# A gated delta rule and two MLPs on one core: split weights of the first MLP stored to DRAM and reloaded as pairs

## What was changed

At m = 0 the first MLP's weights are split as before, and each pair (high and low part, 768 KB) is also stored to a DRAM scratch. For m = 1 to 5 a pair is loaded from there into a ring of four pairs, in one transfer, and ScalarE and GpSimd do no split. A load waits until `project` of the pair that had the slot is done. In the second block (m = 5) the load of f + 2 is issued in this way; the second MLP's weights are split there once into tiles of their own (12, the other four go into the ring at m = 6).

```diff
+        wpair = [sb(f"wpair{i}", [128, 2, 2 * DM], fp32r) for i in range(RING)]
+        whi = [w[:, 0, :] for w in wpair]
+        wlo = [w[:, 1, :] for w in wpair]
+        wsplit = nc.dram_tensor("wsplit", (NF * 128, 4 * DM), fp32).ap()
...
+        def load_pair(e, F):
+
+            f = F % NF
+            e.wait_ge(pr_mm, F - RING + 1)
+            if F < NF + RING:
+                e.wait_ge(pair_st[F % RING], 16 * (NF // RING))
+            elif F < 2 * NF:
+                e.wait_ge(pair_st[f % RING], 16 * (f // RING + 1))
+            e.dma_start(wpair[F % RING][:, :, :].rearrange("p a c -> p (a c)").bitcast(fp32),
+                        wsplit[f * 128:f * 128 + 128, :]).then_inc(pair_ld[F % RING], 16)
...
+            def store_pair(L):
+                e.wait_ge(wlo_sb, L + 1)
+                e.dma_start(wsplit[L * 128:L * 128 + 128, :],
+                            wpair[L % RING][:, :, :].rearrange("p a c -> p (a c)").bitcast(fp32))\
+                    .then_inc(pair_st[L % RING], 16)
...
-                    load_w(NF * (g - 1) + 2 * s + 2)
-                    load_w(NF * (g - 1) + 2 * s + 3)
-            load_w(5 * NF + 2)
+                    for F in (NF * (g - 1) + 2 * s + 2, NF * (g - 1) + 2 * s + 3):
+                        if F < NF:
+                            store_pair(F - 2)
+                            load_w(F)
+                        else:
+                            if F < NF + 2:
+                                store_pair(F - 2)
+                            load_pair(e, F)
+            load_w(NF)
+            load_w(NF + 1)
...
             def split_w(L):
-
-
+                if L >= RING:
+                    e.wait_ge(pr_mm, L - RING + 1)
+                    e.wait_ge(pair_st[L % RING], 16 * (L // RING))
                 e.wait_ge(raw_ld[L % 2], 16 * (L // 2 + 1))
...
-                    split_w(L0 + 2 * s + 2)
+                    if F0 + 2 * s + 2 < NF:
+                        split_w(2 * s + 2)
...
         @block.sync
         def _(e):
             for m in (MT0, NG):
                 for f in range(NF):
+                    if m == MT0 and f + 2 < NF:
+                        load_pair(e, NF * m + f + 2)
                     L = new_split(m, f)
-                    if L is not None:
-                        e.wait_ge(wlo_sb, L - 1)
-                        w, n = weights_of(L)
+                    if L is not None and L + 2 < 2 * NF:
+                        e.wait_ge(wlo_sb, L + 1)
+                        w, n = weights_of(L + 2)
                         e.dma_start(wraw[L % 2][:, :], w[n * 128:n * 128 + 128, :]).then_inc(raw_ld[L % 2], 16)
```

More of the change, by code:

```diff
@@ L56, in gated_delta_then_two_mlps @@
         wraw = [sb(f"wraw{i}", [128, 2 * DM]) for i in range(2)]
-        whi = [sb(f"whi{i}", [128, 2 * DM], fp32r) for i in range(RING)]
-        wlo = [sb(f"wlo{i}", [128, 2 * DM], fp32r) for i in range(RING)]
+        wpair = [sb(f"wpair{i}", [128, 2, 2 * DM], fp32r) for i in range(RING)]
+        whi = [w[:, 0, :] for w in wpair]
+        wlo = [w[:, 1, :] for w in wpair]
+        wsplit = nc.dram_tensor("wsplit", (NF * 128, 4 * DM), fp32).ap()
         ua = [sb(f"ua{i}", [128, TT]) for i in range(2)]
@@ L122, in gated_delta_then_two_mlps @@
         raw_ld = sems("raw_ld", 2)
+        pair_st, pair_ld = sems("pair_st", RING), sems("pair_ld", RING)
         gram_mm, gram_sb = sem("gram_mm"), sem("gram_sb")
@@ L132, in gated_delta_then_two_mlps @@
         whi_sb, wlo_sb = sem("whi_sb"), sem("wlo_sb")
-        h_mm, u12_sb, ghi_sb, glo_sb, acc_mm, acc_sb = (
-            sem(x) for x in ("h_mm", "u12_sb", "ghi_sb", "glo_sb", "acc_mm", "acc_sb"))
+        h_mm, u12_sb, ghi_sb, glo_sb, pr_mm, acc_sb = (
+            sem(x) for x in ("h_mm", "u12_sb", "ghi_sb", "glo_sb", "pr_mm", "acc_sb"))
         xs_hi, xs_lo, out_st = sem("xs_hi"), sem("xs_lo"), sem("out_st")
@@ L142, in weights_of, with pair_loads @@
         def weights_of(L):
-            return (w_mlp1, L % NF) if L < 6 * NF else (w_mlp2, L % NF)
-        W_ALL = 7 * NF
+            return (w_mlp1, L) if L < NF else (w_mlp2, L - NF)
+        def load_pair(e, F):
[7 more added lines that the diff above has]
+                        wsplit[f * 128:f * 128 + 128, :]).then_inc(pair_ld[F % RING], 16)
+        def pair_loads(F):
+            return 16 * ((F - NF) // RING + 1)
         FULL = list(range(KC))
@@ L323, in transpose_y, with hidden @@
                 q_free[0] = (xt_lo, t + 1)
-            def hidden(tile, f, L):
+            def hidden(tile, f):
                 F = NF * tile + f
-                e.wait_ge(wlo_sb, L + 1)
+                if F < NF:
+                    e.wait_ge(wlo_sb, F + 1)
+                else:
+                    e.wait_ge(pair_ld[F % RING], pair_loads(F))
                 if f == 0:
@@ L353, in project @@
                     m = e.matmul(ybank[k][:, :], wh[:, c], glo[F % 2][:, :], start=False, stop=f == NF - 1)
-                if f == NF - 1 and parts[-1] == KC - 1:
-                    m.then_inc(acc_mm, 1)
+                if parts[-1] == KC - 1:
+                    m.then_inc(pr_mm, 1)
             e.wait_ge(con_ld, 32)
@@ L399, in _ @@
                 ahead, tile = g + 1 < NG, g - 1
-                L0 = NF * (g - 1)
                 for s in range(SL):
@@ L403, in _ @@
                     if s == 0:
-                        hidden(tile, 0, L0)
+                        hidden(tile, 0)
                         if ahead:
@@ L411, in _ @@
                     if s:
-                        hidden(tile, 2 * s, L0 + 2 * s)
+                        hidden(tile, 2 * s)
                     cross_a(t, R)
                     if s == 0:
-                        hidden(tile, 1, L0 + 1)
+                        hidden(tile, 1)
                     else:
@@ L430, in _ @@
                     else:
-                        hidden(tile, 2 * s + 1, L0 + 2 * s + 1)
+                        hidden(tile, 2 * s + 1)
                     output_and_state(t, MT[t % 2], P, R)
@@ L501, in read_out @@
             def read_out(tile):
-                e.wait_ge(acc_mm, tile + 1)
+                e.wait_ge(pr_mm, NF * (tile + 1))
                 for k in range(KC):
@@ L530, in _ @@
             for g in range(1, NG):
-                ahead, F0, L0 = g + 1 < NG, NF * (g - 1), NF * (g - 1)
+                ahead, F0 = g + 1 < NG, NF * (g - 1)
                 for s in range(SL):
@@ L554, in _ @@
                         gate(F0 + 2 * s + 1)
-                    split_w(L0 + 2 * s + 3)
+                    if F0 + 2 * s + 3 < NF:
+                        split_w(2 * s + 3)
                     if s == 1 and ahead:
@@ L857, in _ @@
             for g in range(1, NG):
-                ahead, L0 = g + 1 < NG, NF * (g - 1)
+                ahead, F0 = g + 1 < NG, NF * (g - 1)
                 for s in range(SL):
@@ L864, in _ @@
                         zero_tb()
-                    split_w(L0 + 2 * s + 2)
+                    if F0 + 2 * s + 2 < NF:
+                        split_w(2 * s + 2)
                     if t + 1 < NT:
                         scale_v(t + 1)
-                    split_w(L0 + 2 * s + 3)
+                    if F0 + 2 * s + 3 < NF:
+                        split_w(2 * s + 3)
         chain_ctx.close()
-        whi += [sb(f"whi{i}", [128, 2 * DM], fp32r) for i in range(RING, NF)]
-        wlo += [sb(f"wlo{i}", [128, 2 * DM], fp32r) for i in range(RING, NF)]
+        OWN = NF - RING
+        w2hi = [sb(f"w2hi{i}", [128, 2 * DM], fp32r) for i in range(OWN)] + [whi[f % RING] for f in range(OWN, NF)]
+        w2lo = [sb(f"w2lo{i}", [128, 2 * DM], fp32r) for i in range(OWN)] + [wlo[f % RING] for f in range(OWN, NF)]
         ua += [sb(f"ua{i}", [128, TT]) for i in range(2, 4)]
@@ L881, in gated_delta_then_two_mlps @@
         MT0, M1 = NG - 1, 2 * NG
-        LAST1, LEAD = 5 * NF, 3
         def new_split(m, f):
-            L = NF * m + f + LEAD
-            return L if m <= NG and L < W_ALL else None
+            L = NF + f if m == MT0 else NF + OWN + f
+            return L if (m == MT0 and f < OWN) or (m == NG and f < RING) else None
         block = ctx.enter_context(nc.Block())
@@ L908, in hidden @@
                 F = NF * m + f
-                if m <= NG:
-                    e.wait_ge(wlo_sb, F + 1)
+                wh, wl = (whi[f % RING], wlo[f % RING]) if m == MT0 else (w2hi[f], w2lo[f])
+                if m == MT0:
+                    e.wait_ge(pair_ld[F % RING], pair_loads(F))
+                elif m == NG:
+                    e.wait_ge(wlo_sb, NF + f + 1)
                 if f == 0:
@@ L918, in hidden @@
                     c = slice(128 * k, 128 * k + 128)
-                    e.matmul(hbanks[f % 4][:, :], whi[f][:, c], xhi[x][:, k, :], start=k == 0, stop=False)
-                    e.matmul(hbanks[f % 4][:, :], whi[f][:, c], xlo[x][:, k, :], start=False, stop=False)
-                    mm = e.matmul(hbanks[f % 4][:, :], wlo[f][:, c], xhi[x][:, k, :], start=False, stop=k == KC - 1)
```

(22 more changed lines are left out.)

## What the kernel has to compute

```python
# B, H, S, D = 4, 8, 768, 48; 3072 tokens, d_model 384, d_ff 2048, all fp32
k_n = k / (norm(k) + 1e-6)
for t in range(S):                       # a recurrence over 768 tokens
    y[:, :, t] = q[:, :, t] @ state
    v_old = state @ k_n[:, :, t]
    state = state + beta * outer(k_n[:, :, t], v[:, :, t] - v_old)
x = y reshaped to (3072, 384)
h = x @ w_in                             # first MLP
g = where(h >= 1, h, where(h <= -1, 0, (h + 1) ** 2 / 4))
x = g @ w_out
h = x @ w2_in                            # second MLP
out = (h * clip(h + 3, 0, 6) / 6) @ w2_out
```

## The kernel as it stood

| what | value |
|---|---|
| measured time, median of three | 1197.79 us |
| the profiled execution: its own time, and its span | 1199.86 us, 1198.0 us |
| TensorE, VectorE, ScalarE, GpSimd busy | 91%, 75%, 37%, 24% |
| 270 to 380 us (recurrence with the first MLP) | TensorE busy 99.23 of 110 us, VectorE 104.60, ScalarE 42.75, GpSimd 32.07 |
| 600 to 690 us (last group of the recurrence, no inversion) | TensorE 84.21 of 90 us, VectorE 67.31 |
| 850 to 1190 us (second MLP, weights kept) | TensorE 340.00 of 340 us with 1501 matmuls, VectorE 159.45, GpSimd 1.81 |
| first `hidden` matmul and first one of the second block | 114.6 us, 731.8 us |
| granted TensorE clock, 270 to 380 and 850 to 1190 us | 0.97, 1.00 |

### Its profile

How to read it: one execution, slowest core, us unless ns; L and a number is a source line. 1 busy time by engine, 2 the same in 40 slices (tenths; PEclk the granted TensorE clock), 3 DMA queues, 4 the chain that set the end, 5 groups by cost and what they waited for, 6 DMA issues and landing times. The chain is left out here.

```text
span 1198.0 us, 22173 instructions
## 1 busy us (share of the span) xinstructions
PE 1089.0 (91%) x9424; PEld 858.1 (72%) x9424; DVE 903.0 (75%) x1512; ACT 444.2 (37%) x962; POOL 287.9 (24%) x194
## 2 busy tenths in 40 slices
PE   5069989898998899898989999999999999999998
PEld 5057766576666676676667776788888888888886
DVE  7989799979998899879996677998644444445443
ACT  3032433443443433343334445454332323332322
POOL 2521322323323322243223334445200000000000
PEclk7555999999999989899999999999999999999999
DMA  6014212412242222222222213233000000000000
GB/s 251 0 54 160 80 61 96 164 51 77 92 150 74 85 84 85 105 88 84 90 77 85 97 54 94 91 95 103 27 27 1 27 1 27 1 27 1 27 1 26
DMA packets 29922, 84.46 MB, mean 70 GB/s; under 512 B 4096, under 2 KB 4224, under 8 KB 29824
## 3 DMA queue, kind: packets, MB, share of 16 engines
q1 hardware_dynamic: 29824, 83.05, 20.5%
HBM read 78.32 MB, written 4.72 MB: 69 GB/s over the span
## 5 line engine op out<-in xcount | busy, mean ns | idle before, releaser
L837 POOL TENSOR_TENSOR wlo<-wraw,whi 128x768 fp32r<-128x768 f32 x82 | 158.0, 1927 | 413.5 <-ACT whi L494 413.5
L1007 DVE SCALAR_TENSOR_TENSOR gf<-ua,ub 128x512 f32<-128x512 f32 x96 | 68.1, 709 | 179.7 <-ACT ub L964 179.7
L347 PE MATMUL ybank<-ghi,whi 128*128 128x512 f32 x240 | 110.4, 460 | 28.6 <-DVE ghi L711 28.3
L931 PE MATMUL ybank<-ghi,whi 128*128 128x512 f32 x336 | 131.1, 390 | 2.0 <-DVE ghi L1010 2.0
L932 PE MATMUL ybank<-ghi,wlo 128*128 128x512 f32 x336 | 130.8, 389 | 0.0
L1012 DVE TENSOR_TENSOR glo<-gf,ghi 128x512 fp32r<-128x512 f32 x112 | 109.8, 981 | 3.9
L333 PE MATMUL hbank<-xhi,whi 128*128 128x512 f32 x240 | 106.2, 442 | 0.9 <-DVE xlo L697 0.9
L498 ACT ACTIVATE ua<-hbank 128x512 f32<-128x512 f32 x80 | 47.2, 590 | 142.0 <-PE hbank L335 142.0
L348 PE MATMUL ybank<-ghi,wlo 128*128 128x512 f32 x240 | 97.8, 408 | 0.0
L334 PE MATMUL hbank<-xlo,whi 128*128 128x512 f32 x240 | 97.3, 405 | 0.0
L335 PE MATMUL hbank<-xhi,wlo 128*128 128x512 f32 x240 | 97.0, 404 | 0.0
(11 more groups left out here) (156 smaller groups left out, 2397.0 us busy)
## 6 DMA issues: line engine op xcount, KB each, us to landing
wraw<-w_mlp SPq DMA_DIRECT2D x112, 384.0 KB, 3.0
kc<-chain_in SPq DMA_DIRECT2D x48, 448.0 KB, 4.1
kblk<-k_block SPq DMA_DIRECT2D x6, 768.0 KB, 7.0
out_t<-x SPq DMA_DIRECT2D x6, 768.0 KB, 3.2
kg<-gram_in SPq DMA_DIRECT2D x16, 256.0 KB, 5.0
x<-gram_in SPq DMA_DIRECT2D x2, 768.0 KB, 6.0
x<-chain_in SPq DMA_DIRECT2D x1, 1024.0 KB, 13.8
x<-gram_in SPq DMA_DIRECT2D x1, 512.0 KB, 11.6
```

What stands on the lines that cost most here:

```text
L347: e.matmul(ybank[k][:, :], wh[:, c], ghi[F % 2][:, :], start=f == 0, stop=False)
L837: e.tensor_tensor(wlo[L % RING][:, :], wraw[L % 2][:, :], whi[L % RING][:, :].bitcast(fp32), ALU.subtract).then_inc(wlo_sb, 1)
L931: e.matmul(ybank[k][:, :], whi[f][:, c], ghi[f % 4][:, :], start=f == 0, stop=False)
```

## On the chip

The kernel now needs 2.6% less time.

The changed kernel takes 1166.64 us (1166.33 to 1167.52, four runs) against 1198.19 us (1197.49 to 1198.78) for the kernel before in the same session: a ratio of 0.9743, 95% interval 0.9732 to 0.9755, so 31.6 us less. The spans of the two profiled executions are 1165.1 and 1198.0 us, 32.9 us apart. The forecast was 1184.8 us with a range of 1168 to 1196, so the gain is more than twice the 13 us foreseen.

A forecast was written before the change was run, and what follows sets the result against it. It took VectorE's gate operations, lengthened by GpSimd's subtraction, as what TensorE waits for in the recurrence. From 1197.8 us, 18 less in the recurrence and 5 more for the reloads at m = 5 gave 1184.8 us, range 1168 to 1196.

The forecast's parts named there:

- what bounds the kernel and why: Recurrence: TensorE's largest wait is for VectorE's gate, 18.7 us over 42 gates; GpSimd's 1.9 us subtraction lengthens the gate operations.
- the give-back at m = 5: Second block: a reload of 4.8 us against 4.1 us for one f costs 14 x 0.35 = 5 us.
- the size of the gain in the recurrence: Four of the five groups sharing the recurrence, 64 gates: 18 us less, since not all the waits return.
- VectorE's relief: Gate in four groups of the recurrence: VectorE gets back 0.30 + 0.24 = 0.54 us a gate, 35 us in all.
- TensorE's waits for the gate, 29 us: Four groups of the recurrence: TensorE's waits for the gate are worth 64 x 0.45 = 29 us, not all returning.
- The first group (m = 0): First group of the recurrence: as before, since its added stores have slack; no gain or loss counted.

## Looking back

### Why the prediction was wrong

**The main cause.** GpSimd's subtraction of the low weight parts (128 x 768, 1.9 us, twice in a chunk of the recurrence) made VectorE stand still, and VectorE, 90 to 91% busy in the groups that carry an inversion, set their pace. Without it these groups went from 126 or 127 us to 114 or 116, and VectorE's busy time in each from 114 to 116 us to 95. It was shown from both sides: with copy and subtraction put back on scratch tiles the changed kernel took 1207.3 us, and the kernel before with its subtraction cut to 8 columns took 1164.0 us. With only the copies on ScalarE put back it took 1164.2 us, so they had no share.

**Right: what bounds the kernel and why.** The prediction said that the largest wait of TensorE was for the gate on VectorE, that the gate's operations were long because GpSimd's subtraction ran beside them, and that the change would free them. Cast and tensor-tensor went from 728 and 935 ns to 431 and 691, the numbers it had taken from the stretch in which GpSimd rests (428 and 693).

**Right: the give-back at m = 5.** It set a reload of 4.8 us against the 4.1 us of one f and got 5 us for 14 loads. Measured: 4.5 us in the median and up to 6.0, and m = 5 went from 65.1 to 71.2 us, 6.1 longer (70 to 74 us in other runs with the same reload). With half of each reload left out the load took 3.1 us, m = 5 took 66.0 us and the kernel 1160.0 us.

**Wrong: the size of the gain in the recurrence.** The prediction took 18 us; from the first `hidden` matmul to m = 5 the changed kernel is 617.5 - 578.6 = 38.9 us shorter. Three steps failed; the first two carry the miss.

1. VectorE's relief was counted on the gate alone, 0.54 us a gate or 8.6 us a group. It was 20 us a group (114.85 to 94.83 us busy). The inversion's operations were stretched by the subtraction as well: 630 to 339 ns and 425 to 356 ns, 31 of each in a group, are 31 x (0.291 + 0.069) = 11.2 us a group. The gate's first operation (799 to 693 ns) was left out too, 16 x 0.106 = 1.7 us. With the 8.6 these make 21.5 us, near the 20 measured.
2. TensorE's waits for the gate, 29 us, were read as a ceiling, and then cut to 18 without a sum that gives 18. They were no ceiling. The gain also shows in TensorE's busy time: in the second group (m = 1) the length fell by 11.3 us, of which idle time was 7.3 (11.1 to 3.8 us) and busy time 4.0 (114.58 to 110.60), for the same matmuls. An estimate from the granted clock of this group (0.98 before, 0.99 after) is 0.02 x 125.7 - 0.01 x 114.4 = 1.4 us of the 4.0; behind a wait of 3.6 us, at the lower level of the clock, a matmul took 0.63 us against 0.39. What makes up the rest no run shows.
3. The first group (m = 0) was put down as unchanged. It got 5.3 us shorter, all in its last chunk, where the two splits for the next group had stood.

A better bound was there to be read in the profile before. The last group of the recurrence has the splits but no inversion, and takes 109.5 us against 126 or 127 for the three before it: that is how fast TensorE goes when VectorE has time to spare. It also has 144 matmuls fewer (1146 against 1290), so the 16 to 18 us between them are too much. TensorE is busy 8.8 us less there (105.76 against 114.58), so the bound lies between 109.5 and 118.3 us, a gain of 7 to 18 us a group. In the changed kernel the same 144 matmuls make a difference of 4.6 us (110.60 against 106.02), which puts the bound at 114.1 us; the groups came to 114.4 to 115.7. The last group says also where nothing was to be had: the subtraction went from there too and VectorE was busy 10.6 us less, but it went from 109.5 to 110.7 us. Counting 11 to 12 us for each of the three groups, 5 for the end of the first, nothing for the last and 6 against for m = 5 gives the measured difference.

**What took over.** Between the groups TensorE now waits for the inverted matrices. The waits of TensorE from 165 to 690 us in the changed kernel:

```profile
PE R L302 <- DVE XH L679: 10.2, 4, 3.4
PE ybank L379 <- DVE ghi L745: 4.9, 7, 1.6
```

The first was 4.8 us before, the second 28.3. The four transposes behind the inversion (1.9 to 2.2 us each) did not get shorter, so a part of what the last chunk of a group gains is lost in the first chunk of the next.

**How the hold looks in the trace.** A VectorE operation that began 0.30 us into a 1.81 us subtraction took 2.05 us instead of 0.68. From 270 to 600 us the means of VectorE's operations with a PSUM input did not move: its masking of a PSUM bank took 425 ns and its subtraction of one 351 ns, both before and after. The Trainium skill, page "SBUF — State Buffer", section "SBUF: two separate sides", says that GpSimd and a VectorE operation with two SBUF inputs (against a GpSimd operation that reads SBUF), or one in a two-port mode, take a shared pair of ports as an exclusive lock for the whole instruction, and that the other one is fully blocked. The trace agrees with the 2.05 us. Its section "Who interferes with whom" exempts VectorE instructions with at most one SBUF input outside those modes, and the 425 and 351 ns agree.

### What to carry to other kernels

When an operation on another engine stretches VectorE's, count it on every kind of operation that VectorE has in that stretch, not only on those that the waits name. Bound the gain by a stretch of the same kernel that lacks VectorE's extra work, with the TensorE work that it also lacks added back. TensorE's waits are no such bound: here 29 us of them went with a gain of 38.9 us. Where a reload has exactly one pipeline step to land in, compare its landing time with that step; here 4.5 against 4.1 us cost 6 us, and 3.1 us cost 0.9 us.

### What the runs showed of the hardware beyond that

A GpSimd subtraction of 128 x 768 took 1.60 us in the mean with the same tile as both inputs and an fp32 output, and 1.90 us with two tiles and an fp32r output. Added to the changed kernel in the 66 places of the old one, the first cost 17 us and the second, with the copy ahead of it, 41 us. The groups' lengths followed VectorE's busy time: 114 to 116 us with VectorE busy 95 us, 120 with 106, and 125 to 128 with 114 to 115. So the sum of GpSimd's time (16 x 1.6 or 16 x 1.9 us a group) does not give the cost: VectorE lost 11 us of busy time to the first and 20 to the second. That it depends on which VectorE operation a subtraction meets is a reading of this, not shown by a run. Raising the DMA traffic of the recurrence, from 95 to 159 GB/s at m = 1, cost TensorE nothing that can be seen there; with the subtraction cut down and no reload the first block took 581.1 us, with the reload 578.6.
